# Decays up to each token: one reciprocal of the decays that follow it, in place of a second set of scans

## The chip, the cores and the metric

The kernel runs on one core of one Trainium2 chip. The metric is the device time of one execution in microseconds, the median of several executions. Besides the core's engines (TensorE for matmuls, VectorE, ScalarE and GpSimd for elementwise work, SyncE for the DMA queue) nothing takes part.

## What is computed

Gated linear attention over 32 sequences (4 batches, 8 heads) of 768 tokens with a head dimension of 48, and behind it two wide layers over all 3072 tokens:

```python
f = 1.0 / (1.0 + np.exp(-f_logit))
for t in range(S):                       # S = 768
    state = f[:, :, t, :, None] * state + np.einsum('bhd,bhe->bhde', k[:, :, t], v[:, :, t])
    y[:, :, t] = np.einsum('bhd,bhde->bhe', q[:, :, t], state)
...
xn = x / rms * rms_g                     # x: y as 3072 x 384
h = silu(xn @ w_gate) * (xn @ w_val) @ w_out          # 384 -> 1536 -> 384
h2 = h @ w_in2                                        # 384 -> 2048
g = np.where(h2 >= 1, h2, np.where(h2 <= -1, 0, (h2 + 1) ** 2 / 4))
out = g @ w_out2                                      # 2048 -> 384
```

## The kernel before

**Attention in chunks.** The recurrence over tokens is cut into chunks of C = 128 tokens of one batch with its eight heads (24 chunks, and one dummy chunk behind the last). Two heads share the 128 partitions, so a tile of decays is 128 x 4 x 128 (partition, pair of heads, token). Per chunk the kernel forms, for each token t, the product of the decays that *follow* it up to the end of the chunk (`after`, whose last column is 1), the product over the whole chunk (`whole`), and the product of the decays *up to* token t divided by `whole` (`qd`). Keys are multiplied by `after` (`decay_k`), queries by `qd` (`decay_q`); their product in TensorE gives the scores with the right decay between any two tokens, which VectorE then masks.

**How `qd` is made before.** `decay_after` runs four scans from the last token backwards (L892, one for each pair of heads). `decay_upto` multiplies the first decay with the first column of `after` for `whole` (L904), keeps a minimum (L907), takes the reciprocal of the 128 x 4 tile `whole` (L909), and runs four scans from the first token forwards that begin with this reciprocal (L914). `decay_q` waits for them and multiplies by the queries (L933).

**Tiles and order.** Three chunks make a tile of 384 tokens; there are eight tiles. The attention of tiles 2 to 7 is woven by hand into the gated layer of the tile before. That layer runs over j = 0..11 (`gated_mlp`), and TensorE's order within one j is `gate(j)`, `value(j)`, `project_out(j-1)`, each nine matmuls of 384 columns. Each j has three slots, in which `attention(i, slot)` puts a piece of the next tile's attention on each engine. VectorE's order within one j is: slot 3j, the rest of the rounded hidden tile (`rest_h`, L1121), slot 3j+1, `use_gate` (L1110), `use_value` (L1116), slot 3j+2. `decay_upto` stands in slots 5, 15 and 32. The first tile's attention (`first_attention`) runs ahead of all this by itself, and the second tile's (`second_tile`) is woven into the first gated layer, with the splitting of the weights (`split_wb`, L1102) beside it. The second layer pair (`second_mlp`) has no attention in it.

**What waits for what.** Each engine runs its own instructions in the order in which they are written. `gate(j+1)` on TensorE waits for `use_gate(j)` on VectorE (semaphore `gate_used`), since the gate's PSUM bank is read there; the last matmuls of `project_out(j)` (L565) wait for `rest_h(j)`. From the first chunk of the third tile on, the blocks of decayed keys (`block_kd`, L939) are written over the buffer of `after`, stored to DRAM by `store_kd` and loaded back turned; `decay_after` of the next chunk waits for that store (`kd_stored`). `dve.wait_ge(gate_used, ...)` and `then_inc` are the only synchronisation; nothing is scheduled by a planner.

Of the kernel before, what the change touches and what calls it, by code (L numbers as in the profile page):

```python
# [19 lines left out]
ALU = mybir.AluOpType  # L20
# [3 lines left out]
P = 128  # L24
# [9 lines left out]
NP = H // 2  # L34
# [35 lines left out]
def build(nc, qkf, v, v_rows, rms_g, wb, wc, out, y_rows, kd_dram, x_dram):  # L70
    ctx = ExitStack()
    with ctx:
        def sb(name, shape, dt=F32):
            return ctx.enter_context(nc.sbuf_tensor(name, shape, dt))
# [4 lines left out]
        def sem(name):  # L79
            return ctx.enter_context(nc.semaphore(name))  # L80
# [18 lines left out]
        raw = sb("raw", [P, 3, NP, C])  # L99
# [5 lines left out]
        after = after_words[:, :, 1:C + 1]  # L105
        kd_blocks = after_words[:, 0:NB, 0:C]
        qd = sb("qd", [P, 2, NP, C])
# [8 lines left out]
        x_blocks = staging[:, N * (2 * NT - 1):N * 2 * NT]  # L116
        xT = staging[:, N * (NT - 1):N * NT].rearrange("f (a k t) -> f a k t", a=NB, k=KM)
        whole = sb("whole", [P, 2, NP])
        inv_whole = sb("inv_whole", [P, NP])
        xs = sb("xs", [P, DM])  # L120
        columns = sb("columns", [P, 7])
        ssq, mean, rstd, minus_half, eps_col, half_col, unused = (columns[:, k:k + 1] for k in range(7))
# [36 lines left out]
        f_ready = sem("f_ready")  # L159
        after_made = sem("after_made")  # L160
        whole_made = sem("whole_made")
        inv_made = sem("inv_made")
        upto_made = sem("upto_made")
        kd_ready = sem("kd_ready")
        qd_ready = sem("qd_ready")
# [72 lines left out]
        with nc.Block() as block:  # L238
# [643 lines left out]
            def _(dve):  # L882
# [12 lines left out]
                def wait_half_free(n, c):  # L895

                    used = n - (0, 2, 1)[c]
                    if not isinstance(n, int) or used > 0:
                        dve.wait_ge(y_made, used)

                def decay_upto(n, c, raw=raw):

                    dve.wait_ge(after_made, n + 1)
                    nc.vector.tensor_tensor(whole[:, c % 2, :], raw[:, 2, :, 0], after[:, :, 0], ALU.mult)\  # L904
                        .then_inc(whole_made, 1)
                    dve.wait_ge(whole_made, n + 1)
                    nc.vector.tensor_tensor(least[:, 0:NP], least[:, 0:NP], whole[:, c % 2, :], ALU.min)\  # L907
                        .then_inc(least_ready, 1)
                    nc.vector.reciprocal(inv_whole[:, :], whole[:, c % 2, :]).then_inc(inv_made, 1)  # L909
                    dve.wait_ge(inv_made, n + 1)  # L910
                    wait_half_free(n, c)
                    for p in range(NP):
                        f = raw[:, 2, p, :]
                        ins = nc.vector.tensor_tensor_scan(qd[:, c % 2, p, :], f, f, inv_whole[:, p:p + 1],  # L914
                                                           ALU.mult, ALU.bypass)
                    ins.then_inc(upto_made, 1)

                def decay_k(n, c, raw=raw):
                    if isinstance(n, int) and n < CT:
# [84 lines left out]
                def second_tile(i, slot):  # L1004
                    for c in range(CT):
                        n = CT + c
                        o = slot - WINDOW * c
                        if o == 1:
                            decay_after(n)
                        elif o == 2:  # L1010
                            decay_k(n, c)
                            decay_upto(n, c)
                        elif o == 3:
                            decay_q(n, c)
                        elif o == 5:
                            decay_state(1, c)
                        elif o == 7:
                            mask_scores(n)
                        elif o == 9:
                            update_state(n)  # L1020
                        elif o == 12:
                            normalise(n)
                        elif o == 14:
                            rest_x(1, c, tb)
                    if slot == 30:
                        decay_after(CARRIED)
                    elif slot == 31:
                        decay_k(CARRIED, 0)
                        decay_upto(CARRIED, 0)
                    elif slot == 33:  # L1030
                        decay_q(CARRIED, 0)
                        block_kd(CARRIED)
                    elif slot == 35:
                        decay_state(2, 0)

                def attention(i, slot):
# [5 lines left out]
                    elif slot == 3:  # L1042
                        mask_scores(n)
                    elif slot == 5:
                        decay_upto(n + 1, 1)
                    elif slot == 6:
                        decay_q(n + 1, 1)
# [501 lines left out]
```

## Time and profile before

| what | value |
|---|---|
| median of 3 runs | 950.92 us (950.85 to 951.03) |
| the profiled execution | 950.91 us, of which the span is 949.2 us |
| TensorE busy | 932.5 us, 98% of the span |
| VectorE busy | 576.2 us, 61% |
| ScalarE busy | 332.7 us, 35% |
| granted TensorE clock | 1.00 in each of the stretches read |

The span is the time from the first to the last instruction of the profile; 1.7 us of the execution lie outside it. A busy share is a mean over stages with different limits, so the stages are read apart below.

### The profile page before, as it was taken

The numbers are of one execution on the slowest core, as the hardware profiler recorded it, in microseconds if no ns is written. First come the engines' busy times: TensorE is split into PE (matmuls) and PEld (weight loads), VectorE is DVE, ScalarE is ACT, GpSimd is POOL, SyncE is SP. The second block draws the span as 40 slices with busy tenths as digits, with TensorE's granted clock in tenths as the row PEclk, the third lists the DMA queues.
The fourth block names the chain that finished last, engine by engine and source line by source line (L and its number), as shares of the span: only waits on it lengthen the run. The fifth ranks groups of instructions, "written<-read, shape, count | busy, mean of one in ns | idle before, by whom it ended". The sixth has DMA issues, their size and how long they took to land.

```text
span 949.2 us, 20070 instructions
## 1 busy us (share of the span) xinstructions
PE 932.5 (98%) x7909; PEld 848.9 (89%) x7909; DVE 576.2 (61%) x1126; ACT 332.7 (35%) x585; POOL 19.8 (2%) x59
## 2 busy tenths in 40 slices
PE   6899999999999999999999999999999999999998
PEld 5799999999999999999999988888888888888886
DVE  7777866676757757666765665545445455455453
ACT  3444322322323223223324443333243333333333
POOL 0000000000000000000000000000000000000000
PEclk9999999999999999999999999999999999999999
DMA  6551242333232232423323300000000000000000
GB/s 217 195 181 51 73 139 75 105 104 93 82 113 88 88 97 80 144 66 108 104 85 102 117 1 1 0 33 0 1 33 0 33 0 0 33 0 0 33 1 34
DMA packets 50130, 64.38 MB, mean 68 GB/s; under 512 B 13873, under 2 KB 40881, under 8 KB 50097
## 3 DMA queue, kind: packets, MB, share of 16 engines
q1 hardware_dynamic: 50096, 63.92, 21.1%
q8 instruction: 24, 0.39, 0.2%
q14 instruction: 10, 0.07, 0.0%
HBM read 50.92 MB, written 12.98 MB: 67 GB/s over the span
## 4 chain that ended last, share of the span: by engine, by line
PE 94%; DVE 3%; issue 1%; ACT 1%; DMA 0%; POOL 0%; DVEq 0%; POOLq 0%; ACTq 0%
PE gate_ps L539 16%; PE val_ps L539 15%; PE acc L615 14%; PE gate_ps L603 10%; PE val_ps L603 10%; PE acc L561 10%; PE acc L619 7%; PE acc L565 5%; PE pair_ps L423 2%; PE y_ps L456 2%; PE y_ps L472 2%; DVE qd L914 1%; PE pair_ps L461 1%; DVE after L892 1%; DVE low L1102 0%
## 5 line engine op out<-in xcount | busy, mean ns | idle before, releaser
L829 ACT ACTIVATE raw<-raw,columns 128x512 f32<-128x512 f32 x96 | 69.3, 722 | 155.2 <-DVE raw L1180 155.2
L615 PE MATMUL acc<-high 128*128 128x512 f32 x285 | 110.9, 389 | 0.0
L615 PE MATMUL acc<-high,low 128*128 128x512 f32 x285 | 110.9, 389 | 0.0
L539 PE MATMUL gate_ps<-high 128*128 (+1 forms) x288 | 98.2, 341 | 1.4 <-DVE h_buf L1110 0.8
L773 ACT ACTIVATE high<-h_buf 128x384 fp32r<-128x384 f32 x96 | 50.4, 525 | 135.8 <-DVE h_buf L1116 135.7
L539 PE MATMUL val_ps<-high 128*128 (+1 forms) x288 | 98.0, 340 | 0.0
L561 PE MATMUL acc<-high 128*128 128x384 f32 x288 | 96.6, 335 | 0.0
L539 PE MATMUL gate_ps<-high,low 128*128 (+1 forms) x288 | 96.3, 335 | 0.0
L539 PE MATMUL val_ps<-high,low 128*128 (+1 forms) x288 | 96.3, 334 | 0.0
L539 PE MATMUL gate_ps<-low,high 128*128 (+1 forms) x288 | 96.3, 334 | 0.0
L539 PE MATMUL val_ps<-low,high 128*128 (+1 forms) x288 | 96.3, 334 | 0.0
L561 PE MATMUL acc<-high,low 128*128 128x384 f32 x288 | 96.2, 334 | 0.0
L768 ACT ACTIVATE act_buf<-gate_ps 128x384 f32<-128x384 f32 x96 | 47.1, 491 | 135.2 <-PE gate_ps L539 135.2
L836 ACT ACTIVATE high<-qd 128x512 fp32r<-128x512 f32 x96 | 60.7, 632 | 73.1 <-DVE qd L1185 73.1
L619 PE MATMUL acc<-low,high 128*128 128x512 f32 x285 | 80.0, 389 | 0.0
L1180 DVE TENSOR_SCALAR raw<-val_ps 128x512 f32<-128x512 f32 x48 | 33.2, 691 | 76.9 <-PE val_ps L603 76.9
L1116 DVE TENSOR_TENSOR h_buf<-val_ps,h_buf 128x384 f32<-128x384 f32 x96 | 53.5, 558 | 29.5 <-PE val_ps L539 27.8
L1180 DVE TENSOR_SCALAR raw<-gate_ps 128x512 f32<-128x512 f32 x48 | 33.1, 689 | 61.9 <-PE gate_ps L603 61.7
L1126 DVE TENSOR_TENSOR low<-qd,high 128x512 fp32r<-128x512 f32 x96 | 65.8, 685 | 5.7 <-ACT high L836 5.1
L1110 DVE TENSOR_TENSOR h_buf<-gate_ps,act_buf 128x384 f32<-128x384 f32 x96 | 52.4, 546 | 25.8 <-ACT act_buf L768 25.0
L565 PE MATMUL acc<-low,high 128*128 128x384 f32 x288 | 65.6, 335 | 2.3 <-DVE low L1121 2.3
L615 PEld LDWEIGHTS acc<-high 128*128 128x128 f32 x285 | 53.5, 188 | 11.4
(129 smaller groups left out, 1825.8 us busy)
## 6 DMA issues: line engine op xcount, KB each, us to landing
raw<-qkf_dram SPq DMA_DIRECT2D x22, 768.0 KB, 4.6
x_all<-wb_dram SPq DMA_DIRECT2D x12, 576.0 KB, 4.6
v_sb<-v_dram SPq DMA_DIRECT2D x24, 192.0 KB, 2.4
v_early<-v_dram SPq DMA_DIRECT2D x24, 192.0 KB, 2.5
kd_turn_dram<-after SPq DMA_DIRECT2D x18, 256.0 KB, 2.9
kd<-kd_turn_dram SPq DMA_DIRECT2D x72, 64.0 KB, 2.0
out_dram<-x_all SPq DMA_DIRECT2D x5, 768.0 KB, 3.8
x_turn_dram<-x_all SPq DMA_DIRECT2D x18, 192.0 KB, 1.9
```

The lines of the kernel that those rows point to most:

```text
L539: mm = pe.matmul(bank[:, 0:N], wb_part(w, j, part, k), x[:, par, k, :], start=(k == 0 and x is x_hi and w is w_hi), stop=(k == KM - 1 and ...
L561: pe.matmul(acc[:, m, 0:N], wb_part(w, j, 2, m), h_hi[:, j % 2, :], start=(j == 0 and w is w_hi), stop=False)
L565: mm = pe.matmul(acc[:, m, 0:N], wb_part(w_hi, j, 2, m), h_lo[:, j % 2, :], start=False, stop=(j == JB - 1))
L603: mm = pe.matmul(t[:, 0:N2], wc_part(w, j, 0, k), x[:, (i + 1) % 2, k, :], start=(k == 0 and x is x2_hi and w is w_hi), stop=(k == KM - 1 ...
L615: pe.matmul(acc[:, m, 0:N2], wc_part(w, j, 1, m), h2_hi[:, j % 2, :], start=(j == 0 and w is w_hi), stop=False)
L619: mm = pe.matmul(acc[:, m, 0:N2], wc_part(w_hi, j, 1, m), h2_lo[:, j % 2, :], start=False, stop=(j == JC - 1))
L829: nc.scalar.activation(act2_buf[:, j % 2, :], act2_buf[:, j % 2, :], ACT.Square, bias=half_col[:, :], scale=0.5).then_inc(square_ready, 1)
L836: nc.scalar.activation(h2_hi[:, j % 2, :], h2_buf[:, j % 2, :], ACT.Copy)\
L1110: nc.vector.tensor_tensor(h_buf[:, j % 2, :], gate_ps[:, 0:N], act_buf[:, :], ALU.mult)\
L1116: nc.vector.tensor_tensor(h_buf[:, j % 2, :], val_ps[:, 0:N], h_buf[:, j % 2, :], ALU.mult)\
L1126: nc.vector.tensor_tensor(h2_lo[:, j % 2, :], h2_buf[:, j % 2, :], h2_hi[:, j % 2, :].bitcast(F32), ALU.subtract).then_inc(g_lo_ready, 1)
L1180: nc.vector.tensor_scalar(act2_buf[:, j % 2, :], t[:, 0:N2], 1.0, -1.0, ALU.min, ALU.max)\
```

## The change

`qd` before the multiplication by the queries is (product of the decays up to t) / (product of all), which equals 1 / (product of the decays behind t), that is 1 / `after`. The change takes it as one reciprocal of the 128 x 512 tile `after`. The four forward scans, the reciprocal of `whole`, its tile and its semaphore go; `whole` and the minimum stay. The wait for the half of `qd` (`wait_half_free`) now stands ahead of the reciprocal. No other engine's code is touched.

```diff
-        inv_whole = sb("inv_whole", [P, NP])
...
-        inv_made = sem("inv_made")
...
                     nc.vector.tensor_tensor(least[:, 0:NP], least[:, 0:NP], whole[:, c % 2, :], ALU.min)\
                         .then_inc(least_ready, 1)
-                    nc.vector.reciprocal(inv_whole[:, :], whole[:, c % 2, :]).then_inc(inv_made, 1)
-                    dve.wait_ge(inv_made, n + 1)
                     wait_half_free(n, c)
-                    for p in range(NP):
-                        f = raw[:, 2, p, :]
-                        ins = nc.vector.tensor_tensor_scan(qd[:, c % 2, p, :], f, f, inv_whole[:, p:p + 1],
-                                                           ALU.mult, ALU.bypass)
-                    ins.then_inc(upto_made, 1)
+                    nc.vector.reciprocal(qd[:, c % 2, :, :], after).then_inc(upto_made, 1)
```

VectorE's program around slot 5 of a loop tile, before (the scans are the row L914; the rows below it are `decay_q`, `rest_h`, `block_kd` and `use_gate`):

```order
158 L904 TENSOR_TENSOR whole<-raw,after 128x4
159 L907 TENSOR_TENSOR least<-least,whole 128x4
160 L909 RECIPROCAL inv_whole<-whole 128x4
161 L899 REGISTER_ALU
162 L914 SCALAR_TENSOR_TENSOR qd<-raw,inv_whole 128x128 x4
163 L933 TENSOR_TENSOR qd<-raw,qd 128x512
164 L1121 TENSOR_TENSOR low<-h_buf,high 128x384
165 L939 STREAM_TRANSPOSE after<-kd 128x4x4x32
166 L1110 TENSOR_TENSOR h_buf<-gate_ps,act_buf 128x384
```

The same place with the change (line numbers are two to eight lower there):

```order
151 L902 TENSOR_TENSOR whole<-raw,after 128x4
152 L905 TENSOR_TENSOR least<-least,whole 128x4
153 L897 REGISTER_ALU
154 L908 RECIPROCAL qd<-after 128x512
155 L925 TENSOR_TENSOR qd<-raw,qd 128x512
156 L1113 TENSOR_TENSOR low<-h_buf,high 128x384
157 L931 STREAM_TRANSPOSE after<-kd 128x4x4x32
158 L1102 TENSOR_TENSOR h_buf<-gate_ps,act_buf 128x384
```

Five instructions have become one in the same place; everything behind it stands in the order in which it stood.

## Rows read from the trace of the kernel before

**Rows 1.** The page: span, and busy us, share and instructions by engine.

```profile
span 949.2 us, 20070 instructions
PE 932.5 (98%) x7909; PEld 848.9 (89%) x7909; DVE 576.2 (61%) x1126; ACT 332.7 (35%) x585; POOL 19.8 (2%) x59
```

**Rows 2.** By stage: length, PE, PEld, DVE, ACT, POOL busy, clock, DMA share, GB/s.

```profile
0.00:33.70 33.70, 24.25 (x543) 21.92 (x544) 23.39 (x64) 12.78 (x24) 4.00 (x17) 1.00 0.67 240
33.70:99.60 65.90, 62.66 (x738) 58.82 (x738) 53.46 (x111) 28.21 (x51) 2.34 (x6) 1.00 0.35 116
99.60:551.70 452.10, 452.10 (x4894) 442.39 (x4893) 298.32 (x658) 145.06 (x303) 13.46 (x36) 1.00 0.32 97
```

**Rows 3.** Groups of VectorE's instructions by line: busy us, mean ns of one.

```profile
L933 DVE TENSOR_TENSOR qd<-raw,qd 128x512 f32<-128x512 f32 x23 | 15.9, 689 | 0.5
...
L926 DVE TENSOR_TENSOR kd<-raw,after 128x256 f32<-128x256 f32 x23 | 9.7, 420 | 0.5 <-PE pair_ps L423 0.3
...
L909 DVE RECIPROCAL inv_whole<-whole 128x4 f32<-128x4 f32 x25 | 4.3, 172 | 0.0
L907 DVE TENSOR_TENSOR least<-least,whole 128x4 f32<-128x4 f32 x25 | 4.1, 164 | 0.9
L904 DVE TENSOR_TENSOR whole<-raw,after 128x4 f32<-128x4 f32 x23 | 3.6, 156 | 0.0
...
L983 DVE TENSOR_REDUCE least<-least 128x1 f32<-128x4 f32 x1 | 0.1, 147 | 0.0
L991 DVE TENSOR_SCALAR general<-general 1x1 int32<-1x1 f32 x1 | 0.1, 142 | 0.0
```

**Rows 4.** The chain that ended last, first two tiles: start us, us, what.

```profile
7.07 1.62 DVE qd L914 x4
...
40.74 1.62 DVE qd L914 x4
...
60.10 1.61 DVE qd L914 x4
...
80.14 1.21 DVE qd L914 x3
```

**Rows 5.** VectorE and TensorE in order of time (start, us), 98 to 100 us.

```profile
98.98 0.53 DVE L1110 TENSOR_TENSOR h_buf<-gate_ps,act_buf 128x384 f32<-128x384 f32 x1
...
99.66 0.41 PE L539 MATMUL gate_ps<-high 128*128 128x384 f32 x1
```

**Rows 6.** The same, a loop tile, slot 5.

```profile
244.85 0.17 DVE L909 RECIPROCAL inv_whole<-whole 128x4 f32<-128x4 f32 x1
...
246.79 0.69 DVE L933 TENSOR_TENSOR qd<-raw,qd 128x512 f32<-128x512 f32 x1
...
248.50 0.52 DVE L1110 TENSOR_TENSOR h_buf<-gate_ps,act_buf 128x384 f32<-128x384 f32 x1
...
250.07 0.33 PE L539 MATMUL gate_ps<-high 128*128 x1
```

**Rows 7.** The same tile, slot 15 (chunk three).

```profile
265.25 0.55 DVE L1110 TENSOR_TENSOR h_buf<-gate_ps,act_buf 128x384 f32<-128x384 f32 x1
...
267.02 0.33 PE L539 MATMUL gate_ps<-high 128*128 x1
```

**Rows 8.** The same tile, slot 32 (first chunk of the next tile).

```profile
298.17 0.56 DVE L1002 TENSOR_TENSOR low<-x_all,high 128x384 f32 x1 [0.35 <-ACT high L712]
298.65 0.55 DVE L1110 TENSOR_TENSOR h_buf<-gate_ps,act_buf 128x384 f32<-128x384 f32 x1
...
300.04 0.33 PE L539 MATMUL gate_ps<-high 128*128 x1
```

**Rows 9.** The same, start of that tile (slot 0).

```profile
238.36 1.36 DVE L892 TENSOR_TENSOR_SCAN after<-raw 128x127 f32<-128x127 f32 x4 [2.33 <-DMA kd_turn_dram<-after]
239.63 0.54 DVE L1110 TENSOR_TENSOR h_buf<-gate_ps,act_buf 128x384 f32<-128x384 f32 x1
240.60 0.44 PE L539 MATMUL gate_ps<-high 128*128 x1
```

## The prediction

> **What bounds the kernel now.** I read the page first: TensorE is busy for 932.5 of 949.2 us, VectorE for 576.2 [rows 1]. Then the stages. From 99.6 to 551.7 us, the six loop tiles and the last tile (which has no attention woven in), TensorE is busy without a gap, at clock 1.00, while VectorE is busy for 298.3 of 452.1 us. In the first tile TensorE is busy for only 24.3 of 33.7 us, in the second for 62.7 of 65.9, where VectorE has 53.5 [rows 2]. So VectorE's time counts in full where TensorE already waits (0 to 99.6 us), and later only beyond the time that VectorE is ahead of TensorE. The chain that ended last says the same: the scans of L914 stand in it in both early tiles, in stretches of 1.62 us, and in the second tile they are followed by others up to 80 us [rows 4]; in the loop tiles the chain is all TensorE.
>
> **What the change removes and adds.** It is made 25 times: 3 times in the first tile, 4 in the second (three chunks of its own and the first of the next tile), 18 in the six loop tiles; the count of L909 is 25 [rows 3]. Removed on VectorE: a reciprocal of 0.17 us, the hand-over behind it (about 0.04 us, an estimate: 244.85 to 246.79 us is 1.94 us, less 0.17, less 1.62 of scans, less about 0.1 of a register instruction that stays), and four scans, 1.62 us from the first start to the last end [rows 3, 4, 6]: 1.83 us. Added: one reciprocal of 128 x 512, of a length X that no row shows. VectorE is longer by e = X - 1.83 at each of the 25 places. No DMA and no instruction of another engine changes.
>
> **How long X is.** The only reciprocal in the trace has 4 elements a partition and takes 172 ns. An ordinary elementwise instruction costs (689 - 420) / 256 = 1.05 ns an element (L933 against L926) [rows 3].
> - Lower end: the reciprocal is as fast per element as these. X = 0.172 + 508 x 0.00105 = 0.71 us.
> - The rows of the same 4 elements: the two-input product L904 takes 156 ns, the one-input reduction L983 takes 147 [rows 3]. If the 16 or 25 ns more are the price of four reciprocals, one element costs 16/4 + 1.05 = 5.05 or 25/4 + 1.05 = 7.3 ns, and X is 2.74 or 3.88 us.
> - Upper end: L991 with one input and one element takes 142 ns [rows 3]. Then (172 - 141) / 4 = 7.75 ns, and X = 4.11 us.
> - L907 (164 ns) is the row that would speak for less: 8/4 + 1.05 = 3.05 ns, X = 1.72 us. It works in place on two inputs.
>
> I take the middle between L904 and L983, 6.2 ns an element, since a reciprocal has one input like L983 and its direct neighbour is L904: X = 0.172 + 508 x 0.0062 = 3.3 us, e = 1.5 us. The two ends 2.74 and 4.11 stay for the range.
>
> The row shows 172 ns at four elements, 25 ns over the reduction [rows 3]. The Trainium skill, "VectorE: DVE Perf Modes", the walkthrough of the 8-slice pipeline, says that a reciprocal runs as an iterative divide with a repeat count of 8. It speaks against this change. If that means 8 cycles an element at the 0.96 GHz that "Trainium Kernel Development and Optimization" (NeuronCore Architecture) gives, four elements would cost 29 ns over an ordinary instruction, which the 25 ns nearly bear out; an estimate by it is X = 4.4 us, and the sum below would be +49 us in place of +22.
>
> **Where e lies on the path.** First tile: all three stretches precede what TensorE waits for next (the scores' matmuls wait for `decay_q`, the mask and the first normalisation stand behind the next two), so 3e. Second tile: three of its four are in the chain [rows 4]; behind the fourth, `use_gate` ends at 99.51 us and the next gate's first matmul starts at 99.66 [rows 5], so 4e. The 0.15 us I take as the least distance between the two.
>
> Loop tiles, from the end of `use_gate` behind each place to the first matmul of the gate that waits for it:
> - slot 5: 249.02 to 250.07, 1.05 us, less 0.15: 0.90 us of cover [rows 6];
> - slot 15: 265.80 to 267.02, 1.22 less 0.15: 1.07 us [rows 7];
> - slot 32: 299.20 to 300.04, 0.84 less 0.15, and 0.35 us in which VectorE waits for ScalarE ahead of L1002: 1.04 us [rows 8].
>
> `rest_h` has more cover there than `use_gate`, and the queries of slot 5's chunk, ready at 247.48 us, are read only behind the gate that begins at 250.07 [rows 6], 2.6 us later; so neither is what comes late first. Once e is over 1.07, TensorE waits 3e - 3.01 us a tile. There is one more wait: behind slot 32, `block_kd` comes later against TensorE by (e - 0.35) - (e - 1.04) = 0.69 us; its store to DRAM is what the next `decay_after` waits for, already 2.33 us before, and the `use_gate` behind that ends at 240.17 us, 0.43 us before its gate, 0.28 with the 0.15 taken off [rows 9]. That adds 0.41 us. A tile costs 3e - 2.6, six of them 18e - 15.6.
>
> **Sum:** 7e + 18e - 15.6 = 25e - 15.6. With e = 1.47: 10.3 us in the first two tiles and 10.9 in the loop tiles, 21.2 us. The profiled execution took 950.91 us (span 949.2 and 1.7 outside), the median is 950.92, so the two are one: 950.9 + 21.2 = **972 us**. With X = 2.74 (e = 0.91) the loop tiles hide all: +6.4 us, 957. With X = 3.88 (e = 2.05): +35.7, 987. With X = 4.11: +41.4, 992.
>
> **The rivals.**
> - *The reciprocal is as cheap as any other instruction* (X = 0.71). Then e = -1.12: VectorE is faster at each place. In the first tile this gives at most 3 x 1.12, less about 0.5, because the second chunk's scans then wait for ScalarE's sigmoid instead: 2.8 us. In the second tile it can give back no more than TensorE's idle 65.9 - 62.7 = 3.2 us [rows 2]; in the loop tiles nothing. About 945 us, faster. For it: nothing forces the 25 ns to be a price per element, they could be a longer start. It decides below X = 1.75 or so. Against it: the excess is there over every row of as few elements. Chance 0.11.
> - *X near the scans' time* (1.75 to 1.9, the reading of L907): no change, 951 us. Chance 0.04.
> - *Slow, but hidden in the loop tiles*, because X is at its low end or the cover is larger than I read: 7e alone, 957 to 961 us. Chance 0.14, and a part of the forecast's case below 962.
> - *Dearer*: X of 4.1 us and over, so +41 us and over, 992 to 1000 us. For it L991 as the measure of the start. By the skill's repeat count this is the case. Chance 0.17.
> - *TensorE's clock falls* in the longer waits of the first tile. The granted clock is 1.00 there although TensorE stands idle for 9.4 of 33.7 us [rows 2]. If it fell to 1.2 GHz for a fifth of the 24.3 us in which TensorE is busy there, that fifth would take twice as long: 5 us on top. Chance 0.1, within the other cases.
>
> **How the numbers follow.** The forecast's own case, X from 2.9 to 4.1 us, has 0.54 and gives 961 to 992 us. With the hidden case below it (0.14) and the nearest part of the dearer one (0.12 of its 0.17), the range 955 to 994 us holds 0.8. Below it lie the two cheap cases (0.15). A measurement of this kernel tells no change from about 0.2% (1.9 us): faster 0.11, within 0.2% 0.04, slower 0.85.
>
> **What the changed profile would show.** One RECIPROCAL row of 128 x 512, 25 times, with its mean: X by itself. The scans of L914 gone, 40 us of VectorE's busy time with them, and 25X in their place. The first gate of the first tile (33.7 us before) at about 33.7 + 3e, 38 us; the third tile's start (99.6) at about 99.6 + 7e, 110 us; each loop tile, 64.6 us before (452.1 / 7), longer by about 1.8 us, with waits of TensorE at L539 for L1110's successor of 0.3 to 0.6 us each. The last layers unchanged at 949.2 - 551.7 = 397.5 us. I am wrong if X is below 2.7 or over 4.1 us, or if the loop tiles stay at 64.6 us though X is over 3.

## The result: 2.6% slower, and the profile after

| | before | with the change |
|---|---|---|
| median of 4 runs | 950.95 us (950.85 to 951.03) | 975.1 us (973.7 to 977.3) |
| profiled execution, and its span | 950.91 us, 949.2 us | 975.59 us, 973.9 us |

The ratio is 1.0256, with a 95% interval of 1.0236 to 1.0276. The forecast was 972 us.

The page of the changed kernel, its busy times and the new group of instructions, answers to [rows 1, 3]:

```profile
span 973.9 us, 19953 instructions
PE 944.5 (97%) x7909; PEld 853.1 (88%) x7909; DVE 613.6 (63%) x1026; ACT 332.9 (34%) x585; POOL 19.6 (2%) x59
...
L908 DVE RECIPROCAL qd<-after 128x512 f32<-128x512 f32 x25 | 83.7, 3348 | 0.0
```

The reciprocal of 128 x 512 takes 3.35 us where the scans and what went with them took 1.83. VectorE is busy 37.4 us longer (613.6 - 576.2; 25 x 1.52 is 38), and TensorE, whose work is unchanged, waits for it in part. TensorE's own busy time grows too, by 12.0 us with the same 7909 matmuls: in the first two tiles the same matmuls ran at a lower clock, and the profile counts some of the waiting as busy time (in the loop tiles, at clock 1.00, TensorE's busy time grew by 5.7 us).

The same stages as in [rows 2], cut where the first gate of the first tile, the gate behind the seventh place (j = 11 of the first gated layer, 99.66 us before) and the last layers begin (length, then PE, PEld, DVE, ACT and POOL busy, the granted clock, DMA share, GB/s):

```profile
0.00:40.40 40.40, 28.74 (x543) 26.05 (x544) 27.97 (x52) 12.76 (x24) 3.80 (x17) 0.87 0.57 197
40.40:113.90 73.50, 64.41 (x738) 60.35 (x739) 59.61 (x95) 28.39 (x51) 2.27 (x6) 0.98 0.32 106
113.90:576.40 462.50, 457.81 (x4892) 441.06 (x4893) 324.85 (x586) 145.12 (x303) 13.49 (x36) 1.00 0.31 95
576.40:973.90 397.50, 393.51 (x1738) 325.66 (x1736) 201.13 (x297) 146.66 (x207) 0.00 (x0) 1.00 0.03 12
```

| stage | before | after | longer | the sum's term with e = 1.52 |
|---|---|---|---|---|
| up to the first gate (first tile) | 33.7 | 40.4 | 6.7 | 3e = 4.6 |
| second tile | 65.9 | 73.5 | 7.6 | 4e = 6.1 |
| loop tiles and the last | 452.1 | 462.5 | 10.4 | 18e - 15.6 = 11.8 |
| last layers | 397.5 | 397.5 | 0 | 0 |

What the terms leave over in the two early tiles stands beside a granted clock of 0.87 and 0.98. Both were 1.00 before [rows 2]. The prediction calls 99.6 us the start of the third tile. What stands there is the last gate of the first gated layer, and the next layer's first gate starts at 104.78 us; since all seven early places lie ahead of the cut, the sums do not change by it.

The waits in a loop tile are as the prediction placed them. TensorE in order of time in one of them, the gates behind slots 32, 5 and 15 (between them the gate behind the `decay_after` that waits for the store):

```profile
252.69 0.44 PE L537 MATMUL gate_ps<-high 128*128 x1 [0.29 <-DVE h_buf L1102]
...
258.60 0.44 PE L537 MATMUL gate_ps<-high 128*128 x1
...
268.53 0.44 PE L537 MATMUL gate_ps<-high 128*128 x1 [0.27 <-DVE h_buf L1102]
...
285.90 0.45 PE L537 MATMUL gate_ps<-high 128*128 x1 [0.15 <-DVE h_buf L1102]
...
319.49 0.44 PE L537 MATMUL gate_ps<-high 128*128 x1 [0.29 <-DVE h_buf L1102]
```

The last row is the gate behind slot 32 of the next tile. In the kernel before, the gate of that place stands at 300.04 us [rows 8], and the one a tile earlier is

```profile
234.95 0.33 PE L539 MATMUL gate_ps<-high 128*128 x1
```

The waits in brackets are idle time alone. From the start of the last three matmuls of L563 to the gate it is normally 0.52 us (three matmuls at 0.17); here it is 0.98 (slot 32), 0.97 (slot 5) and 0.83 (slot 15), so 0.46, 0.45 and 0.31 us are lost, and 0.11 more each time because the second matmul of the gate starts 0.28 instead of 0.17 us behind the first. That is 0.57, 0.56 and 0.42 us; the terms for e = 1.52 were 0.48 (slot 32), 0.62 (slot 5) and 0.45 (slot 15). The store's wait was put at 0.41 us. The distance from the scores' matmuls to the gate behind them grew from 0.88 us [239.72 to 240.60 us before] to 1.03 (257.57 to 258.60), so 0.15. The four make 1.70 us. From gate to gate a loop tile takes 66.80 us (252.69 to 319.49) where it took 65.09 (234.95 to 300.04), and over all six tiles it is 10.4 us, the figure of the table.

### The profile page after: what moved, and what is told of

Same layout as the page of the kernel before. It is cut to its first block, busy times and chain, and to the rows that moved or that the text cites. A ratio compares the mean times of both kernels' runs of the same rounds, so it can differ in the third digit from the quotient of the medians.

```text
span 973.9 us, 19953 instructions
## 1 busy us (share of the span) xinstructions
PE 944.5 (97%) x7909; PEld 853.1 (88%) x7909; DVE 613.6 (63%) x1026; ACT 332.9 (34%) x585; POOL 19.6 (2%) x59
## 4 chain that ended last, share of the span: by engine, by line
PE 84%; DVE 11%; issue 3%; DMA 2%; ACT 1%; DVEq 0%; POOL 0%; SPq 0%; POOLq 0%; ACTq 0%
PE gate_ps L537 14%; PE acc L613 13%; PE val_ps L537 13%; PE gate_ps L601 10%; PE val_ps L601 10%; PE acc L617 7%; PE acc L559 7%; DVE qd L908 4%; PE acc L563 3%; PE y_ps L454 2%; DVE after L890 1%; PE pair_ps L421 1%; PE y_ps L470 1%; DMA kd_turn_dram<-after 1%; DVE h_buf L1102 1%
## 5 line engine op out<-in xcount | busy, mean ns | idle before, releaser
L537 PE MATMUL gate_ps<-high 128*128 (+1 forms) x288 | 100.2, 348 | 8.8 <-DVE h_buf L1102 7.9
L908 DVE RECIPROCAL qd<-after 128x512 f32<-128x512 f32 x25 | 83.7, 3348 | 0.0
L563 PE MATMUL acc<-low,high 128*128 128x384 f32 x288 | 65.9, 336 | 5.4 <-DVE low L1113 5.3
L537 PEld LDWEIGHTS gate_ps<-high 128*128 128x128 f32 x288 | 54.0, 188 | 17.3 <-issue 8.5
```

The source lines that it names most:

```text
L537: mm = pe.matmul(bank[:, 0:N], wb_part(w, j, part, k), x[:, par, k, :], start=(k == 0 and x is x_hi and w is w_hi), stop=(k == KM - 1 and ...
L563: mm = pe.matmul(acc[:, m, 0:N], wb_part(w_hi, j, 2, m), h_lo[:, j % 2, :], start=False, stop=(j == JB - 1))
L908: nc.vector.reciprocal(qd[:, c % 2, :, :], after).then_inc(upto_made, 1)
```

## The experiments

All times are compared with runs of the kernel before on the same chip, 950.9 to 951.2 us median in each group.

**The reciprocal in the loop tiles alone.**

```diff
+                    if isinstance(n, int):
+                        nc.vector.reciprocal(inv_whole[:, :], whole[:, c % 2, :]).then_inc(inv_made, 1)
...
+                    else:
+                        wait_half_free(n, c)
+                        nc.vector.reciprocal(qd[:, c % 2, :, :], after).then_inc(upto_made, 1)
```

The edit is against the kernel before. `n` is a plain number in the first seven chunks, which keep the reciprocal of `whole` and the four scans; in the 18 chunks of the loop tiles it is not.

> The first seven chunks keep the scans, the 18 of the loop tiles take the reciprocal. Theory (each place costs e = 3.35 - 1.83 = 1.52 us less what VectorE is ahead): 18e - 15.6 = +11.8 us over before, about 962.7 us, with waits of TensorE at the gate only, each under 1 us, and the clock at 1.00 throughout. Rival (VectorE's added time counts wherever it stands): 18/25 of the 24 us, +17.4 us, 968. Rival (the loop tiles hide it, the loss is all in front): no change, 951.

Measured: 961.21 us, +10.0, ratio 1.0105 (1.0090 to 1.0121), mean clock 0.999 to 1.000 in every run. The first theory holds; its 11.8 was 1.8 too high. Both rivals fall (+17.4, and 0). TensorE's waits by releaser, in this kernel:

```profile
PE gate_ps L539 <- DVE h_buf L1114: 4.9, 18, 0.8
```

Idle before a gate, in us, times and longest. Before, this row was one wait of 0.8 us, which lies in the second tile and is also among these 18; the other 17 are at most 0.3 us each.

**The reciprocal in the first seven chunks alone** (the same branch with its two arms exchanged).

> The first seven chunks take the reciprocal, the loop tiles keep the scans. Theory: 7e = +10.6 us in full, and on top what TensorE's lower clock costs in the waits of the first two tiles, some 3 us by the third tile's start in the changed kernel (+14.3 us): 964 to 966 us. Together with the run that has the reciprocal in the loop tiles alone it gives the whole 24 us if the two parts are separate. Rival (the clock costs nothing, VectorE alone counts there): 961.5 us.

Measured: 966.62 us (964.5 to 967.7), +15.4, ratio 1.0165 (1.0151 to 1.0179). With the +10.0 above the two parts make 25.4, against 24.2 in the changed kernel: they add up to within the scatter. 7e is 10.6, so 4.8 us are more than VectorE's; the rival without a price for the clock, 961.5 us, lies below every run. The mean clock is 0.989 to 0.995. The loop tiles take 65.09 us from gate to gate, as before, so the whole loss lies in front of them.

**The first tile's three chunks alone, and the second tile's four alone** (against the kernel with the first seven; CT is 3).

```diff
-                    if isinstance(n, int):
+                    if isinstance(n, int) and n < CT:       # the other kernel: n >= CT
```

> The reciprocal in the three chunks of the first tile alone, scans elsewhere. Theory: 3e = 4.6 us, and about 1.5 us on top for the granted clock, which falls in the waits of that tile: 957 us, with a scatter between runs of 1 us or more. Rival (the clock costs nothing beside VectorE's work): 955.5 us and no scatter.

> The reciprocal in the four chunks made during the second tile alone. Theory: 4e = 6.1 us, and up to 2 us on top for the fall of the clock behind the wait of 2.3 us at the third place: 957 to 959 us. Together with the run on the first tile it gives the run with both (+15.4 us) if their parts are separate: 15.4 - 6 = 9. Rival (the second tile's three waits of before give some cover): under 956 us.

Measured: 956.87 us for the first tile, +6.0, ratio 1.0060 (1.0046 to 1.0074); 960.59 for the second, +9.7, ratio 1.0099 (1.0083 to 1.0114). The rivals without the clock, 955.5 and under 956 us, lie below every run. The sum of the two, 15.7, is that of both together (15.4). Over 3e and 4e they have 1.4 and 3.6 us, the second more than the up to 2 us that I gave it. Where it lies is in that kernel's chain, behind its first reciprocal in the second tile (start, us, what):

```profile
40.63 3.27 DVE qd L911
...
44.54 0.56 DVE low L1125
...
45.15 1.33 PE acc L565 x3
46.47 2.88 PE gate_ps L539 x9
49.35 1.48 PE pair_ps L423 x24
50.83 2.03 PE val_ps L539 x9
```

and in the chain of the kernel before at the same place:

```profile
43.61 0.79 PE acc L565 x3
44.40 1.57 PE gate_ps L539 x9
45.97 0.88 PE pair_ps L423 x24
46.85 1.76 PE val_ps L539 x9
```

The same four stretches of matmuls take 7.72 us instead of 5.00. The stage's granted clock says why, and what TensorE did before it fell:

```profile
40.00:45.00 5.00, 2.02 (x12) 1.39 (x10) 4.93 (x7) 1.02 (x2) 0.00 (x0) 0.95 0.59 197
45.00:50.00 5.00, 4.86 (x30) 4.42 (x34) 3.12 (x6) 1.83 (x5) 0.00 (x0) 0.50 0.30 69
50.00:55.00 5.00, 5.00 (x46) 4.82 (x41) 3.24 (x4) 1.59 (x2) 0.00 (x0) 0.87 0.51 210
...
65.00:70.00 5.00, 2.68 (x13) 2.26 (x12) 4.97 (x6) 0.53 (x2) 0.00 (x0) 0.83 0.14 50
70.00:75.00 5.00, 5.00 (x52) 4.62 (x50) 3.42 (x7) 3.17 (x7) 0.00 (x0) 0.82 0.64 220
```

In the 5 us in which it waits for VectorE (3.02 us without a break) it is busy for 2.02; then its clock is at 0.50, that is 1.2 GHz, while it works. The work behind the longer wait runs at half speed for some 6 us. A second fall at 65 to 75 us costs 1.02 + 0.85 + 2.52 us for stretches that take 0.79 + 0.44 + 1.76 before, 1.4 us. The two falls are 4.1 us, and the span of this profiled execution is 10.2 us longer than before (959.4 against 949.2): 4e + 4.1 = 10.2.

**Filler matmuls against the fall of the clock.**

```diff
-                    keep_warm(WARM_SCORES)                              # 6
+                    keep_warm(16)
                     for n in range(CT):
...
-                            keep_warm(WARM_SCORES)
+                            keep_warm(16 if n == 0 else WARM_SCORES)
```

> The changed kernel with more filler matmuls behind the scores of the first two chunks (16 in place of 6), so that TensorE does not stand idle there for over 2 us. Theory: the granted clock stays at 1.00 in the first tile; the attention's matmuls there no longer take 1.5 in place of 0.87 us; 2 to 3 us come back, 972 to 973 us, and the runs scatter less than 973.7 to 977.3. Rival: the low clock lies beside VectorE's work, no change, 975.

Measured: 975.32 us median, ratio 1.0249 (1.0234 to 1.0263), no faster than the changed kernel. But its five runs fall in two groups: 972.3 and 972.4 us at a mean clock of 0.998, and 975.3, 975.9 and 976.1 at 0.994 or 0.993. The filler does not keep the clock up reliably: in the profiled execution, one of the two fast ones, the clock still fell in the first tile (0.66 from 10 to 15 us). As a cure for the fall, and in that the runs would scatter less, the expectation failed (they span 3.9 us, against 3.6 without the filler); as for what a fall costs, the runs agree with it. In that execution the second tile kept its clock, though TensorE stood waiting there as long as in the kernel above:

```profile
45.00:50.00 5.00, 2.08 (x13) 1.44 (x11) 4.93 (x7) 1.07 (x2) 0.00 (x0) 1.00 0.60 197
```

From the first gate to the gate behind the seventh place it took 71.9 us there (38.79 to 110.69) against 65.94 before, 6.0 us longer, which is 4e and nothing more. A second kernel has six more filler calls ahead of the first chunk's scores (`keep_warm(6)` in front of `score_alone(0, 0)`):

> The changed kernel with filler matmuls in both waits of the first chunk (6 more ahead of its scores, 16 in place of 6 behind them) and 16 behind the second chunk's scores. The run before it with less filler gave 972.3 us where the clock's mean was 0.998 and 975.3 to 976.1 where it was 0.993 or 0.994. Theory (a fall of the clock costs some 0.6 us for each 0.001 of its mean): the first tile no longer falls, the fall near 90 us stays; 972 to 973 us. Rival (the filler itself delays the work behind it): 975 us or more at a clock of 0.998.

Measured: 975.11 us median, and again apart by the clock: 971.96 us in the one run with a mean clock of 1.000, 974.2 to 977.1 in the four with 0.994 to 0.996. So the median misses the 972 to 973 us expected. The first tile now holds its clock in the profiled execution (its first gate starts at 38.34 us, 4.62 after that of before, which is 3e), but the clock falls in the second, the first time earlier than near 90 us, at 50:

```profile
10.00:15.00 5.00, 4.01 (x60) 3.91 (x61) 4.90 (x9) 0.63 (x1) 0.00 (x0) 1.00 0.78 272
...
50.00:55.00 5.00, 5.00 (x47) 4.32 (x47) 3.37 (x6) 2.90 (x5) 0.00 (x0) 0.66 0.34 108
...
70.00:75.00 5.00, 3.61 (x13) 3.52 (x14) 4.97 (x9) 1.01 (x2) 0.00 (x0) 0.67 0.00 0
```

The rival, that the filler delays the work behind it, is ruled out by the run of 971.96 us. Which of the waits brings the clock down in an execution stays open: the same kernel differs from run to run. Without any fall, the kernel with the change and this filler takes 972.0 us, 21.1 more than before; the change without filler had no execution at a clock of 1.000.

**The same reciprocals in halves, spread over the slots of the loop tiles.**

```diff
+                    if isinstance(n, int):
+                        recip_half(n, c, 0)
+                    recip_half(n, c, 1)
...
+                def recip_half(n, c, half):
+                    if half == 0:
+                        dve.wait_ge(after_made, n + 1)
+                    wait_half_free(n, c)
+                    pairs = slice(half * NP // 2, (half + 1) * NP // 2)
+                    ins = nc.vector.reciprocal(qd[:, c % 2, pairs, :], after[:, pairs, :])
+                    if half:
+                        ins.then_inc(upto_made, 1)
...
                         decay_k(n + 1, 1)
+                        recip_half(n + 1, 1, 0)
...
                         decay_after(n + 2)
+                        recip_half(n + 2, 2, 0)
...
                         decay_k(n + 3, 0)
+                        recip_half(n + 3, 0, 0)
```

The first halves stand in slots 2, 13 and 31 of a loop tile, the second ones where `decay_upto` stands, in slots 5, 15 and 32. The first seven chunks take both halves one behind the other in the old place.

> The changed kernel with the reciprocal of the loop tiles in two halves of two pairs of heads, the first put some slots earlier, with the rounding and gating instructions of VectorE between them. VectorE's total time is a little longer (a second start each time, about 0.1 us). Theory (what counts is how late the gate's product comes behind one piece): no place exceeds its cover of about 1 us, the loop tiles take 64.6 us again, 10 us come back, about 965 us. Rival (VectorE's total time counts): 975 to 977 us.

Measured: 968.63 us (966.2 to 971.6), ratio 1.0181 (1.0161 to 1.0202), though VectorE is busy for 614.4 us, a little longer than with the reciprocal in one piece. The rows of TensorE's waits:

```profile
PE acc L563 <- DVE low L1126: 5.4, 2, 3.0
...
PE gate_ps L537 <- DVE h_buf L1115: 3.7, 2, 2.3
```

The gate's matmuls wait twice, and these two are the early ones (the run with the first seven chunks alone had 3.6 us in 2); in the changed kernel it was 20 times, 7.9 us. But this view counts idle time of the matmuls alone. The gate's weight loads, from 120 to 560 us, still wait once in each loop tile:

```profile
PEld gate_ps L537 <- DVE h_buf L1115: 2.2, 6, 0.4
```

It is the gate behind slot 13, where the first half (1.75 us) now stands behind the four scans of `decay_after` (1.35 us). From gate to gate a loop tile takes 65.46 us (251.20 to 316.64 is 65.44), 0.4 over the 65.09 of before and 1.4 under the 66.82 of the changed kernel. So 8.1 of the 10.4 us come back in the loop tiles, and not the 10 expected. The first theory holds for the old places in slots 5, 15 and 32, where no loss is left, and not for slot 13, where the first half went; VectorE's total time as the measure is excluded. The rest of the loss is in the early tiles: in the profiled execution 15.5 of 17.7 us. They have two starts in place of one at each of the seven places (about 0.7 us, an estimate from 3.35 us in one piece and twice 1.72 in two) and a lower clock, with a mean of 0.989 to 0.994 over the executions.

**Half of the reciprocal in the loop tiles, in its old place.**

```diff
+                    else:
+                        nc.vector.reciprocal(inv_whole[:, :], whole[:, c % 2, :]).then_inc(inv_made, 1)
+                        wait_half_free(n, c)
+                        nc.vector.reciprocal(qd[:, c % 2, 0:NP // 2, :], after[:, 0:NP // 2, :])
+                        dve.wait_ge(inv_made, n + 1)
+                        for p in range(NP // 2, NP):
...
```

The edit is against the kernel before; the arm shown is that of the 18 chunks of the loop tiles, and behind the loop's head stands the scan of pair p.

> In the loop tiles two pairs of heads take the reciprocal (128 x 256) and two the scans; the first seven chunks keep all scans. By the rows for 128 and 512 elements the place is longer than before by about 0.8 us. Theory (0.9 to 1.07 us of cover at each of the 18 places): nothing is lost, 951.2 us, although VectorE works some 14 us more. Rival (the loss is in proportion to what is added, as +10.0 us for 1.52): +5 us, 956.

Measured: 950.99 us against 950.87, ratio 1.0001 (0.9992 to 1.0010). The rival's 956 us is excluded. The page's busy times of this kernel, and its VectorE in slot 5 of a loop tile:

```profile
PE 932.4 (98%) x7909; PEld 848.7 (89%) x7909; DVE 587.5 (62%) x1108; ACT 333.2 (35%) x585; POOL 19.7 (2%) x59
...
244.57 0.17 DVE L919 RECIPROCAL inv_whole<-whole 128x4 f32<-128x4 f32 x1
244.66 1.72 DVE L921 RECIPROCAL qd<-after 128x256 f32<-128x256 f32 x1
246.30 0.76 DVE L925 TENSOR_TENSOR_SCAN qd<-raw,inv_whole 128x128 f32<-128x128 f32 x2
247.10 0.69 DVE L944 TENSOR_TENSOR qd<-raw,qd 128x512 f32<-128x512 f32 x1
```

From the small reciprocal to `decay_q` it is 2.53 us, 0.6 more than in [rows 6], and VectorE is busy 11.3 us longer than before. All of it is hidden, at 18 places: a loop tile takes 65.09 us from gate to gate, as before. The limit lies between the two: 0.6 us a place cost nothing, 1.52 cost 10 us. Taken from the losses at the three gates (0.57, 0.56 and 0.42 of 1.52), VectorE was ahead by 0.95 us at slot 32, 0.96 at slot 5 and 1.10 at slot 15; I had read 1.04, 0.90 and 1.07.

**The reciprocal measured by its size.** Five reciprocals and five products by one of 1, 2, 8, 32 and 128 elements, in the last tile.

> The changed kernel with five more reciprocals of 1, 2, 8, 32 and 128 elements a partition and five products by one of the same sizes, in the last tile; its own time is not of interest. With the one of 4 elements (172 ns, before) and of 512 (3347 ns) they give the price of a start and of an element. Theory: (3347 - 172) / 508 = 6.25 ns an element and a start of 147 ns, as the 147 ns of the reduction: 153, 160, 197, 347 and 947 ns, against about 145 to 275 ns for the products. Rival (the price is not straight in the size, a fixed surcharge of some 20 ns and a dearer long tile): the small ones lie off this line.

The groups of VectorE's instructions by shape, the last two figures busy us and mean ns:

```profile
L1149 DVE RECIPROCAL xs<-g_rows 128x128 f32<-128x128 f32 x1 | 0.9, 932 | 0.0
...
L1149 DVE RECIPROCAL xs<-g_rows 128x32 f32<-128x32 f32 x1 | 0.3, 333 | 0.0
...
L1149 DVE RECIPROCAL xs<-g_rows 128x8 f32<-128x8 f32 x1 | 0.2, 184 | 0.0
...
L1148 DVE TENSOR_SCALAR xs<-g_rows 128x128 f32<-128x128 f32 x1 | 0.2, 151 | 0.0
...
L1149 DVE RECIPROCAL xs<-g_rows 128x1 f32<-128x1 f32 x1 | 0.1, 139 | 0.0
...
L1148 DVE TENSOR_SCALAR xs<-g_rows 128x1 f32<-128x1 f32 x1 | 0.1, 132 | 0.0
```

The price is straight in the size: (932 - 139) / 127 = 6.24 ns an element up to 128, (3348 - 139) / 511 = 6.28 up to 512, with a start of about 133 ns. The expected values lie 13 to 15 ns over the measured ones, since the start is 133 and not 147. The expected slope of 6.25 held. The products take 120 to 151 ns for 1 to 128 elements and were expected up to 275. The 4-element reciprocal of the kernel before (172 ns) lies 14 ns over this line (133 + 25 = 158); why was not tried.

**GpSimd in VectorE's place.** From the second tile on, GpSimd makes the tile as a power, and VectorE nothing of it.

```diff
+                    nc.gpsimd.tensor_tensor(qd[:, c % 2, :, :], after,
+                                            minus_one[:, :].unsqueeze(2).to_broadcast([P, NP, C]), ALU.pow)
```

> The first tile keeps the scans; from the second tile on GpSimd makes the reciprocal as a power of -1 of the 128 x 512 tile, and VectorE has neither scans nor reciprocal. If GpSimd takes under some 4 us for it, VectorE has 1.8 us less at 22 places: the second tile gives back up to 3.2 us of TensorE's idle time, about 948 us, faster than before. If it takes 10 us or more (128 x 1 takes 0.56 us, so the price per element is open), the queries are late and each chunk stalls TensorE: over 1000 us.

Measured, in one execution: 2657 us. The group of GpSimd's powers, busy us and mean ns:

```profile
L403 POOL TENSOR_TENSOR qd<-after,minus_one 128x512 f32<-128x512 f32 x22 | 1804.2, 82007 | 114.1 <-DVE after L919 114.1
```

One power of this tile takes 82.0 us, where VectorE's scans take 1.62, and 22 of them make 1804 us. As a way to take the work off VectorE it is no use.

## Why the prediction was right

The forecast was 972 us and the median is 975.1, +24.2 against +21.2. The path was right: in full in the early tiles, and only above the cover in the loop tiles. The 3 us between are a term that the sum put at nothing, the clock. The signs named for the changed profile were short for the same reason: the first gate came at 40.4 us and not 38, and the gate behind the seventh place at 113.9 and not 110.

- **X.** Taken as 3.3 us, measured 3.35. This was luck in good part. The value 6.2 ns an element is the middle between L904 and L983 (5.05 and 7.3), and no row said that the middle was right; the measured slope is 6.28. It came out by two errors that cancel: the start is 133 ns and not 147, and the 4-element row lies 14 ns high. What the rows did give was a range, 2.74 to 4.11.
- **The repeat count of 8** in the Trainium skill ("VectorE: DVE Perf Modes", the 8-slice walkthrough): read as 8 cycles an element at 0.96 GHz, it gave 4.4 us and +49. The measured 6.28 ns are 6.0 cycles at that clock, so the measurement decides against this reading of the page; that the divide is iterative and dear fits.
- **Early tiles, 7e.** As VectorE's part this holds: where the clock stayed at 1.00, the first tile was 4.62 us longer (3e = 4.56) and the second 6.0 (4e = 6.08). The execution without any fall of the clock is 21.1 us slower, and 10.6 (7 x 1.52) + 10.4 (from gate to gate in the loop tiles) is 21.0.
- **Loop tiles, 18e - 15.6.** The form was right, free below about 1 us and full above, and so were three of its four waits. The term for the store of the blocks was too large: 0.41 us a tile against 0.15. With e = 1.52 the term is 11.8, and 10.0 was measured by the medians and 10.4 from gate to gate. In the sum, which took e as 1.47, the term was 10.9, since the e that was a little short made up for part of this. The length of a loop tile before was misread: 452.1 / 7 is 64.6, but the stage is not seven whole tiles, and from gate to gate a tile takes 65.09 us. The sign that was built on it, longer by about 1.8 us, came at 1.73 (66.82 against 65.09).
- **The clock.** The rival had a chance of 0.1 and a price of 5 us, in the first tile. It is what happened in every execution of the changed kernel (mean clock 0.990 to 0.996), and by the medians it cost 1.4 us in the first tile and 3.6 in the second, where I had not looked for it, because TensorE's idle time there was small before (3.2 of 65.9 us). It explains why the median is 975.1 and not 972. The changed kernel's runs scatter over 3.6 us with it, where those of before, at a mean clock of 0.999 to 1.000, scatter over 0.2 in that group and over up to 1.4 in the others.
- **Cheap, near the scans' time, hidden, and dearer:** all excluded by the one row of 3348 ns, except the hidden case, which the loop tiles' +10.0 us excludes.

## What to carry to other kernels

Five instructions replaced by one say nothing about time: look up what one element of the new one costs, and if the trace has it only at a tiny size, take the difference to its neighbours of the same size as the price of those few elements. That gives a range and no value: 2.7 to 4.1 us here, for 3.35. Off the critical path, a longer instruction is free up to what its engine is ahead at that place, here about 1 us, and beyond that it costs in full at every place; the same work in two pieces with the waited-for instructions between them is nearly free again (0.4 in place of 1.7 us a tile). Where TensorE comes to wait longer, the work behind the wait can also run at half clock, so that a wait can cost more than its length, here by 4.1 us in one execution at two waits.

## What the runs showed of the hardware

- VectorE's reciprocal takes 133 ns and 6.24 to 6.28 ns for each element of a partition, in float32, from 1 to 512 elements; the product with a scalar in float32 takes 132 ns for one element and 151 for 128.
- GpSimd's power of a tile of 128 x 512 in float32 takes 82.0 us.
- Four scans of 128 elements take 1.62 us from the first start to the last end, 3.2 ns an element, half of the reciprocal's price.
- TensorE's clock went to 0.50 of full speed behind a wait for VectorE of 3.0 us in a stretch in which it was busy for 2.0 of 5 us. In another execution it stayed at 1.00 behind such a stretch (busy for 2.1 of 5 us), and one kernel took from 971.96 to 977.12 us with the falls.
